# Second tile's softmax ahead of layer 1, with its probabilities split in two

### Which function is being tuned?

```python
def _attn_ref(q, kv, w_sr):            # q (1, 12288, 128), kv (1, 384, 32, 128), w_sr (128, 128)
    r = 4
    kv_pool = kv.reshape(B, H // r, r, W // r, r, C).mean(axis=(2, 4))
    kv_flat = kv_pool.reshape(B, -1, C) @ w_sr          # 768 keys
    k = v = kv_flat
    s = 1.0 / np.sqrt(C) * (q @ k.transpose(0, 2, 1))
    s = s - s.max(-1, keepdims=True)
    a = np.exp(s)
    a /= a.sum(-1, keepdims=True) + 1e-09
    return a @ v

def _moe_ref(x, w_in, w_out):          # w_in (128, 2048), w_out (2048, 128)
    h = x @ w_in
    g = np.where(h >= 1, h, np.where(h <= -1, 0.0, (h + 1) ** 2 / 4.0))
    return g @ w_out

def _moe2_ref(x, w_in, w_out):
    h = x @ w_in
    g = h * (1.0 / (1.0 + np.exp(-1.702 * h)))
    return g @ w_out

out = _moe2_ref(_moe_ref(_attn_ref(q, kv, w_sr), w_in1, w_out1), w_in2, w_out2)
```

### What does the change do?

Only the ramp is changed. Three chunks and then one chunk of the first 512 keys are projected separately (PARTS); tile 2's first two score chunks come ahead of tile 0's subtraction of the maximum. Tile 1's maximum is made in two parts and spread by a matmul in tile 0's values instead of through DRAM; VectorE adds it to the first pair from PSUM, and GpSimd to the other two pairs from a copy in key_max. ScalarE takes the exponentials ahead of and among the first units. GpSimd then splits the probabilities into second_probs, and tile 1's values are three passes a chunk in place of one plain product. Its splits of w_in2 and w_out2 (m = 2, 3) move behind that. second_probs lies where s_sb lies. Tile 2's maximum is copied to the PSUM bank ps_y2, and VectorE subtracts it from there (third_shift). The third query tile is loaded ahead of the weights.

```diff
-    POOL_GROUPS = (0, 3, 6, 9)
+    POOL_GROUPS = (0, 2, 6, 8)
+    PARTS = ((0, 3), (3, 4), (4, 6))
...
+        with ExitStack() as ramp:
+            second_probs = sb(ramp, "second_probs", [P, 2, KC, T], F32R)
         s_sb = sb(ctx, "s_sb", [P, 2, KC, T])
...
+            def second_shift(p):                                   # GpSimd
+                pool.wait_ge(second_max_copied, 1)
+                pool.wait_ge(shifted, p)
+                pair = s_keys(1, 1, slice(2 * p, 2 * p + 2))
+                nc.gpsimd.tensor_tensor(pair, pair, key_max[:, :].unsqueeze(1).to_broadcast([P, 2, T]),
+                                        ALU.add).then_inc(shifted, 1)
...
+            def split_second_probs(p):
+                chunks = slice(2 * p, 2 * p + 2)
+                probs = s_keys(1, 1, chunks)
+                if p == 0:
+                    pool.wait_ge(pv_done, KC)
+                    pool.wait_ge(second_exp_left, 1)
+                pool.wait_ge(exp_done, PAIRS + p + 1)
+                nc.gpsimd.tensor_copy(second_probs[:, 0, chunks, :], probs).then_inc(second_probs_hi, 1)
+                pool.wait_ge(second_probs_hi, p + 1)
+                pool.wait_ge(part_sum_done, p + 1)
+                lower(second_probs[:, 1, chunks, :], probs, second_probs[:, 0, chunks, :]).then_inc(second_probs_lo, 1)
...
+            k_lower(0)
+            q_lower(2, q2_lo[:, :], q2_sb[:, :], q2_hi[:, :])
             w_upper(0, 0)
             pool.wait_ge(max_masked, 1)
             w_lower(0, 0)
-            pool.wait_ge(k_copied, 2)
-            pool.wait_ge(k_hi_done, 2)
-            lower(k_lo[:, :], k_sb[:, :], k_hi[:, :]).then_inc(k_lo_done, 1)
-            q_lower(2, q2_lo[:, :], q2_sb[:, :], q2_hi[:, :])
+            k_lower(1)
             w_upper(0, 1)
-            pool.wait_ge(o_left_scaled, QUADS // 2)
+            second_shift(1)
+            second_shift(2)
             w_lower(0, 1)
-            w_upper(2, 0)
-            w_upper(2, 1)
-            w_lower(2, 0)
-            w_lower(2, 1)
-            pool.wait_ge(shifted, PAIRS)
-            w_upper(3, 0)
-            w_upper(3, 1)
-            q_lower(3, q_lo[:, :], q_sb[:, 1, :], q_hi[:, :])
-            w_lower(3, 0)
-            w_lower(3, 1)
-            pool.wait_ge(v_hi_done, 1)
-            lower(v_lo[:, :, :], v_sb[:, :, 0:C], v_hi[:, :, :]).then_inc(v_lo_done, 1)
+            v_lower()
+            for p in range(PAIRS):
+                split_second_probs(p)
+                if p == 1:
+                    q_lower(3, q_lo[:, :], q_sb[:, 1, :], q_hi[:, :])
+            for m in (2, 3):
+                w_upper(m, 0)
+                w_upper(m, 1)
+                w_lower(m, 0)
+                w_lower(m, 1)
             w_upper(1, 0)
...
                 for b in range(QUADS):                             # TensorE, first_values
+                    if c == KC - 2 and b == QUADS // 2:
+                        pe.wait_ge(max_masked, 2)
+                        nc.tensor.matmul(ps_second_max(), minus_ones[:, :], spread[:, :], start=True,
+                                         stop=True).then_inc(second_max_spread, 1)
...
+                if is_number(t, 1):                                # value_chunk
+                    if c % 2 == 0:
+                        pe.wait_ge(second_probs_lo, c // 2 + 1)
+                    three_passes(ps_o(t), v_hi[:, c, :], v_lo[:, c, :], second_probs[:, 0, c, :],
+                                 second_probs[:, 1, c, :], start=(c == 0), stop=(c == KC - 1)).then_inc(pv_done, 1)
+                    return
...
-            whole_scores(0, 3)
             project_v(0)
             project_k(0)
+            whole_scores(0, 3)
             whole_scores(1, 3)
-            whole_scores(0, 4)
-            whole_scores(0, 5)
-            whole_scores(1, 4)
-            whole_scores(1, 5)
             project_v(1)
             project_k(1)
+            whole_scores(0, 4)
+            whole_scores(1, 4)
+            whole_scores(0, 5)
+            whole_scores(1, 5)
+            score_chunk(2, 0)
+            project_v(2)
+            project_k(2)
+            score_chunk(2, 1)
             subtract_maximum()
             for c in range(KC):
                 first_values(c)
-            score_chunk(2, 0)
-            score_chunk(2, 1)
+            score_chunk(2, 2)
+            score_chunk(2, 3)
             first_inputs()
-            score_chunk(2, 2)
+            score_chunk(2, 4)
             step(2, 0, 2)
-            score_chunk(2, 3)
-            pe.wait_ge(s_early, KC + 2)
+            score_chunk(2, 5)
+            pe.wait_ge(s_early, KC + 4)
             step(2, 0, 3)
-            score_chunk(2, 4)
-            pe.wait_ge(s_early, KC + 3)
+            pe.wait_ge(s_early, KC + 5)
             step(2, 0, 4)
             step(2, 0, 5)
-            score_chunk(2, 5)
...
             copy(v_hi[:, :, :], v_sb[:, :, 0:C]).then_inc(v_hi_done, 1)     # ScalarE
+            copy_second_maximum()
             scale_right()
+            exponential_second_half(0)
             act.wait_ge(x_turned, 2)
             copy(x_hi[:, 0, 2 * P:T], ps_x_turned(1)).then_inc(x_hi_done, 1)
+            exponential_second_half(1)
             step(2, 0, 2)
-            act.wait_ge(s_early, KC + 4)
+            exponential(1, 1, 1)
             step(2, 0, 3)
-            exponential(1, 1, 0)
-            evacuate_chunk(2, 0, 4)
+            act.wait_ge(s_early, KC + 5)
+            evacuate_chunk(2, 0, 5)
             step(2, 0, 4)
-            exponential(1, 1, 1)
+            exponential(1, 1, 2)
             step(2, 0, 5)
-            exponential(1, 1, 2)
-            evacuate_chunk(2, 0, 5)
...
             fold_maximum(0)                                        # VectorE
-            spread_first_maximum()
-            for p in range(PAIRS):
-                maximum(1, 1, p)
+            mask_maximum(0)
+            dve.wait_ge(s_early, KC + 1)
+            third_evacuate(1)
+            maximum(1, 1, 1)
+            maximum(1, 1, 2)
             fold_maximum(1)
+            mask_maximum(1)
+            second_shift()
             scale_left()
             split_first()
-            dve.wait_ge(s_early, KC)
-            for c in range(4):
+            for c in range(2, KC - 1):
                 third_evacuate(c)
+            add_keys(1, 1, 0)
             unit_full(2, 2)
-            shift(1, 1, 0)
+            add_keys(1, 1, 1)
             unit_full(2, 3)
             maximum(2, 0, 0)
-            shift(1, 1, 1)
-            shift(1, 1, 2)
             unit_full(2, 4)
-            add_keys(1, 1, 0)
+            add_keys(1, 1, 2)
             unit_full(2, 5)
-            add_keys(1, 1, 1)
-            add_keys(1, 1, 2)
+            invert(1)
+            maximum(2, 0, 1)
             unit_full(2, 6)
-            invert(1)
-            unit_full(2, 7)
...
```

More of the change, by code:

```diff
@@ L149, in ps_s @@
             if is_number(t, 2):
-                return ps_y2[:, :] if c >= 3 else ps_ring[:, (0, 0, 2)[c], c % 2 * T:(c % 2 + 1) * T]
+                if c < 2 or c == KC - 1:
+                    return (ps_y1 if c < 2 else ps_y2)[:, :]
+                return ps_ring[:, 0 if c < 4 else 2, c % 2 * T:(c % 2 + 1) * T]
             if is_number(t, 3):
@@ L167, in s_keys, with ps_second_max @@
             return s_third[:, chunks, :] if is_number(t, 2) else s_sb[:, slot, chunks, :]
+        def ps_second_max():
+            return ps_ring[:, 1, T:2 * T]
         def spread_keys_max(t):
@@ L226, in encoder_kernel @@
         max_spread = sem("max_spread")
+        third_max_banked = sem("third_max_banked")
         row_split = sem("row_split")
@@ L231, in encoder_kernel @@
         first_chunk_max = sem("first_chunk_max")
+        second_left_max = sem("second_left_max")
+        second_max_spread = sem("second_max_spread")
+        second_max_copied = sem("second_max_copied")
+        second_exp_left = sem("second_exp_left")
         first_eps = sem("first_eps")
@@ L252, in encoder_kernel @@
         pt_lo_last = sem("pt_lo_last")
+        second_probs_hi = sem("second_probs_hi")
+        second_probs_lo = sem("second_probs_lo")
         pv_done = sem("pv_done")
@@ L373, in spread_max @@
             def spread_max(t):
-                sp.wait_ge(max_turned_done, t)
-                at_least(sp, max_spread, (t - 1) * 16)
+                sp.wait_ge(max_turned_done, t - 1)
+                at_least(sp, max_spread, (t - 2) * 16)
                 sp.dma_start(max_row, max_turned[0:QB, :]).then_inc(max_stored, 16)
-                sp.wait_ge(max_stored, t * 16)
+                sp.wait_ge(max_stored, (t - 1) * 16)
                 if not is_number(t, 3):
@@ L456, in q_upper_and_lower, with k_lower @@
                 q_lower(t, q_lo[:, :], q_sb[:, slot, :], q_hi[:, :])
+            def k_lower(b):
+                keys = slice(FIRST_KEYS, NK) if b else slice(0, FIRST_KEYS)
+                pool.wait_ge(k_copied, b + 1)
+                pool.wait_ge(k_hi_done, b + 1)
```

(127 more changed lines are left out.)

33 lines of the change are left out of this document (17 added, 16 removed).

### What does the profiler show before the change?

The page is one execution under the profiler, slowest core; times in us unless marked ns, Lnnn a source line. Parts: engine busy times, 40 slices in busy tenths (PEclk is TensorE's granted clock), DMA queues, the critical chain, the costliest instruction groups (busy, mean ns, idle before and its releaser), DMA issues.

```text
span 1272.7 us, 17056 instructions
## 1 busy us (share of the span) xinstructions
PE 1264.3 (99%) x5512; PEld 1029.1 (81%) x5512; DVE 991.2 (78%) x1134; ACT 1003.5 (79%) x1070; POOL 1122.5 (88%) x481
## 2 busy tenths in 40 slices
PE   8999999999999999999999999999999999999999
PEld 4667888888888888888888888888888888888887
DVE  6897877967878779687796797877968778667784
ACT  3687788887787887878888778788787888788676
POOL 5758999999999999999999999999999999989440
PEclk9999999999999999999999999999999999999999
DMA  9100100100001001000010000000100000000000
GB/s 352 39 25 12 31 17 17 34 17 17 17 17 33 17 17 28 7 32 17 17 33 17 17 17 17 33 17 17 30 6 30 17 17 26 9 17 18 1 8 17
DMA packets 18402, 35.72 MB, mean 28 GB/s; under 512 B 3264, under 2 KB 3648, under 8 KB 18112
## 3 DMA queue, kind: packets, MB, share of 16 engines
q1 hardware_dynamic: 18080, 35.10, 8.5%
q10 hardware_dynamic: 288, 0.20, 0.0%
HBM read 28.90 MB, written 6.39 MB: 28 GB/s over the span
## 4 chain that ended last, share of the span: by engine, by line
PE 98%; DMA 1%; DVE 0%; POOL 0%; SPq 0%; issue 0%; ACT 0%; DVEq 0%
PE ps_ring L554 18%; PE ps_ring L556 18%; PE ps_ring L555 18%; PE ps_y L700 13%; PE ps_y L699 13%; PE ps_y L705 13%; PE ps_y L730 1%; DMA kv_sb<-in_kv_t 1%; PE ps_ring L581 0%; PE ps_two L651 0%; PE ps_y L679 0%; PE ps_ring L679 0%; PE ps_y L581 0%; POOL kv_sb L439 0%; PE ps_ring L631 0%; SPq L353 0%
## 5 line engine op out<-in xcount | busy, mean ns | idle before, releaser
L446 POOL TENSOR_TENSOR g_lo<-g,g_hi 128x1024 fp32r<-128x1024 f32 x351 | 899.0, 2594 | 80.5 <-DVE g L1301 75.6
L1292 DVE SCALAR_TENSOR_TENSOR g_hi<-g,ps_ring 128x1024 fp32r<-128x1024 f32 x182 | 221.8, 1219 | 136.3 <-ACT g L1065 136.3
L1046 ACT ACTIVATE g<-ps_ring 128x1024 f32<-128x1024 f32 x191 | 196.2, 1027 | 165.1 <-PE ps_ring L556 163.5
L700 PE MATMUL ps_y<-g_hi,w_lo 128*128 128x512 f32 x746 | 290.2, 389 | 0.0
L699 PE MATMUL ps_y<-g_hi,w_hi 128*128 128x512 f32 x746 | 290.2, 389 | 0.0
L705 PE MATMUL ps_y<-g_lo,w_hi 128*128 128x512 f32 x746 | 229.6, 389 | 0.0
L1301 DVE SCALAR_TENSOR_TENSOR g<-g,ps_ring 128x1024 f32<-128x1024 f32 x186 | 225.6, 1213 | 0.0
L1065 ACT ACTIVATE g<-g 128x1024 f32<-128x1024 f32 x186 | 197.8, 1064 | 5.2
L1048 ACT ACTIVATE g_hi<-ps_ring 128x1024 fp32r<-128x1024 f32 x191 | 194.8, 1020 | 3.6 <-PE ps_y L705 3.6
L1060 ACT ACTIVATE g<-ps_ring 128x1024 f32<-128x1024 f32 x186 | 191.9, 1032 | 1.6 <-PE ps_ring L556 1.6
L699 PEld LDWEIGHTS ps_y<-g_hi,w_hi 128*128 128x128 f32 x746 | 140.1, 188 | 29.1
(11 more groups left out here) (166 smaller groups left out, 1710.8 us busy)
## 6 DMA issues: line engine op xcount, KB each, us to landing
q_sb<-in_q_t SPq DMA_DIRECT2D x24, 256.0 KB, 3.7
kv_sb<-in_kv_t SPq DMA_DIRECT2D x12, 512.0 KB, 9.4
inv_sum<-inv_row SPq DMA_DIRECT2D x23, 256.0 KB, 3.3
out_t<-y_sb SPq DMA_DIRECT2D x23, 256.0 KB, 3.6
key_max<-max_row SPq DMA_DIRECT2D x22, 256.0 KB, 3.5
w_raw<-in_moe_w_in SPq DMA_DIRECT2D x2, 1024.0 KB, 17.9
max_row<-max_turned SPq DMA_DIRECT2D x23, 2.0 KB, 1.3
inv_row<-inv_turned SPq DMA_DIRECT2D x23, 2.0 KB, 1.3
```

Source lines behind the costliest of these rows:

```text
L446: return nc.gpsimd.tensor_tensor(dst, src, upper.bitcast(F32), ALU.subtract)
L700: nc.tensor.matmul(dst[:, :], w_lo[:, f], r_hi[:, cols], start=False, stop=False)
L1046: nc.scalar.activation(g2[:, slot, :], ps_h2(it, k), ACT.Gelu_apprx_sigmoid).then_inc(g2_done, 1)
L1292: nc.vector.scalar_tensor_tensor(out=g1_hi[:, uu % 2, :], in0=g1[:, uu % 2, :], scalar=1.0, in1=ps_h1(it, k), op0=ALU.min, op1=ALU.max).th ...
```

### How fast was the old version?

| | us |
|---|---|
| median of 3 runs | 1273.85 |
| lowest, highest | 1273.38, 1275.10 |
| profiled execution | 1274.49 |
| its span in the trace | 1272.7 |

### Faster or slower?

The change made the kernel slower by a fifth of a per cent, where 1.1 us less had been forecast.

The account below looks back on a forecast made before the run. TensorE was taken to bound the first 60 us, where the change acts; -1.5 - 1.0 + 0.4 + 0.3 + 0.7 = -1.1 us gave 1272.7 us, range 1270.8 to 1274.8 us.

Parts of the forecast that it names:

- TensorE is the bound in the first 60 us, and 1.5 us are gained ahead of the first subtraction.: First 60 us: TensorE runs almost without gaps; two score chunks of tile 2 moved ahead of the first maximum's subtraction gain 1.5 us.
- the half microsecond that had been allowed: First maximum's subtraction, at 27.48 us before: it should start between 0.5 us earlier and 0.3 us later.
- VectorE's last window sums, expected to end no earlier: Ahead of the first subtraction: VectorE's last window sums, done at 22.83 us before, wait for data and should not end later.
- The extra maximum pass, the smaller projections and VectorE's new addition were to give back 0.7 us.: First 60 us: extra maximum pass and smaller projections give back 0.4 us, VectorE's addition ahead of the scaling perhaps 0.3.
- Eighteen split passes in place of twelve plain ones save 1.0 us.: Tile 1's values: twelve plain passes take 5.14 us, eighteen split passes 4.1 us, 1.0 us less.
- GpSimd's chain ends near 56 us and TensorE waits 0.7 us for the last pair.: Tile 1's values: GpSimd's 20.6 us from about 35.3 us; TensorE reaches chunk 4 near 55.3 us and waits 0.7.
- The feared stretching of this chain to 5 us more: Tile 1's values: GpSimd's chain stretches beside VectorE's, wait 5.7 us, kernel 1277.7 us; chance of slower by over 0.2%: 0.10.
- After it the loop is bound by the same TensorE passes, and nothing there gives this back.: Behind the first 60 us: the loop stays bound by the same TensorE passes, so the whole 1.1 us gain remains.
- A rival named beforehand, a fall in the first 25 us: Start of the kernel after, named before its second trace: clock falls while window sums are awaited; no chance given.

### Why was the prediction wrong?

The main cause first. The kernel became slower because tile 3's maximum and shift, on VectorE, did not move forward when TensorE's work did, and the shift ran beside a GpSimd operation that made it longer. TensorE reached its next layer-1 product at 78.2 us, 1.95 us earlier than before, and waited 2.27 us for a unit of VectorE queued behind the two shifts of tile 3, so it went on at 80.67 us, 0.28 us later than before in the first trace of each kernel (about 1.5 us later by an estimate from the spans of all executions). In two of the three traces with such a wait its clock then fell to 1.2 GHz for about 3.4 us, which cost 1.6 us more; a mean clock of 0.999 in 9 of the 22 executions of after fits that. With GpSimd kept away from the shifts and the fold of the maximum put back in its old place, the wait was gone, the clock stayed, and the kernel took 1273.02 us in place of 1276.6 (before on the same chips: 1273.85 and 1273.70). From there to the end all seven traces take the same 1192.3 to 1192.5 us, apart from that 1.6, so no other loss is hidden behind it.

Point by point:

- **TensorE is the bound in the first 60 us, and 1.5 us are gained ahead of the first subtraction.** The mechanism is right, the size is right only within the spread of the traces. In the first trace of after the subtraction began at 26.53 us in place of 27.48, which is earlier than the half microsecond that had been allowed, and two more score chunks lay ahead of it, 1.4 us of work: 2.3 us gained. In its second trace it began at 27.62 us, which leaves 1.3. VectorE's last window sums, expected to end no earlier, ended 1.1 us earlier. The extra maximum pass, the smaller projections and VectorE's new addition were to give back 0.7 us. The layer-1 product ahead of tile 1's values began 1.54 us earlier (50.80 against 52.34), so 0.8 of the 2.3 was given back.
- **Eighteen split passes in place of twelve plain ones save 1.0 us.** Right. From that product to the second pass of tile 3's scores the trace has 7.10 us before and 6.73 after. The 6.73 hold a wait of about 0.5 us, so the passes saved 0.9.
- **GpSimd's chain ends near 56 us and TensorE waits 0.7 us for the last pair.** Right. It ended at 55.75 us (53.36 + 2.39), and TensorE waited 0.36 us for it. The feared stretching of this chain to 5 us more did not occur.
- **"After it the loop is bound by the same TensorE passes, and nothing there gives this back."** This is the step that failed. Between the place where the gain was made and the loop lies iteration 3 of the ramp. It was counted as TensorE's, whose digits of busy time are nines there. In both traces of the kernel before, though, TensorE goes on at 80 us within 0.05 us of the end of VectorE's unit (80.34 and 80.39; 80.06 and 80.11): VectorE was as late as TensorE to a fifth of a microsecond. The two shifts ahead of that unit followed TensorE's own results (through ScalarE's y_hi and VectorE's y_lo), but tile 3's maximum, on its way through DRAM, had landed only 1.1 us before they used it, and 0.4 us in the second trace. So a gain of TensorE passed this place up to that much and no further, unless the fold of the maximum moved forward too. It did not: it began at 69.72 us against 69.57. VectorE did begin the stretch 1.95 us earlier, and used that up. Its first operation there, x_lo, took 1.64 us in place of 0.69, beside GpSimd's w_lo, which the change had moved there, and the fold had been put behind one more shift and one more unit, with one maximum fewer ahead, 1.1 us in all. No run took the stretch of x_lo away; that part is read from the traces alone.
- **No term for GpSimd beside VectorE's shifts.** GpSimd's w_lo of 2.4 us began at 74.90 us and ran beside the first 1.27 us of the first of the two shifts, which took 2.35 us in place of 1.49; the two took 3.48 in place of 2.63. By itself neither cause explains the wait. With the fold early alone (and ScalarE's exponentials in their old order with it) the shifts began at 74.61 us and took 4.91 us, and the time stayed at 1276.56. With GpSimd held back alone they took 2.36 us and the wait fell to 1.04 us, the time to 1274.25. With both, the shifts ended at 77.14 us (74.43 + 2.71) and the view of waits had none left there.
- **No term for the clock.** The two traces of long executions have the granted clock at 0.5 right behind a wait of 2.24 or 2.12 us. The trace with a wait of 1.04 us, the trace without one, and one trace with a wait of 2.27 us have it at 1.00. The change thus cost more than the wait that it made. A rival named beforehand, a fall in the first 25 us, did not occur in the second trace of after, whose clock is 1.00 between 10 and 20 us.

The 1.1 us that had been forecast are close to what the kernel with both edits shows against before, 0.8 us by the medians, though the interval of its ratio (0.9984 to 1.0002) leaves it open whether it is faster at all. The closeness is in part luck: at 78 us the first traces of after and before are 1.95 us apart, not 1.1, and single traces of one kernel differ by up to 1.1 us.

### What carries over to other kernels?

Before a gain made early is carried to the end of the sum, look for the next places where the bounding engine is released by another one, and how much slack each has: compare the end of the other engine's operation with the start of the next pass, even where the view of waits lists nothing. A gap of two tenths of a microsecond in a row of nines was the only sign here. Then ask what the other engine's work there waits for, and how long before its use each input landed: the maximum's 0.4 to 1.1 us was all that could pass. When one engine's queue is rearranged, follow each result that goes on a long path (here a maximum through DRAM, 4.9 us from the store's start at 71.14 to the shift at 76.00) and keep it ahead of what can wait. And look at what GpSimd does in the microseconds of a VectorE operation on the path.

### What did the runs show of the hardware?

**VectorE beside GpSimd.** Tile 3's shift, a tensor_tensor with both inputs in SBUF, took 1.2 us where GpSimd was idle (two in 2.36 us). Where GpSimd's w_lo, also a tensor_tensor from SBUF, was already running, the shift stood nearly still until w_lo was done. It took 1.49 us with w_lo beside it for 0.41, 1.79 with 0.71, 2.35 with 1.27, and 3.40 with 2.34. What it took above 1.21 is in all four the time that the two ran together, less 0.13 to 0.15 us. The other way round, a w_lo that began while a shift was running took 3.38 us in place of 2.4. Tile 2's shift with its maximum in PSUM did not stretch: in after's trace it took 1.20 us in the middle of two w_lo of GpSimd.

```profile
64.86 4.76 POOL L459 TENSOR_TENSOR w_lo<-w_raw,w_hi 128x1024 fp32r<-128x1024 f32 x2
...
67.46 1.20 DVE L1334 TENSOR_TENSOR s_third<-s_third,ps_y 128x1024 f32<-128x1024 f32 x1
```

The Trainium skill, page "SBUF — State Buffer", section "Who interferes with whom", states that "A DVE instruction with two SBUF inputs contends with a GpSimd instruction that reads SBUF", while one with at most one SBUF input does not, outside the modes that use both ports. By that rule, the traces agree: 1.2 against up to 3.40 us for the shift from SBUF, 1.20 for the one from PSUM.

**TensorE's clock.** After a wait of 2.1 to 2.3 us, behind some 50 us (28 to 78 us) in which the view of waits has nothing above 0.4 us, the granted clock was halved from 2.4 to 1.2 GHz in two of three traces, and passes stood 0.43 us apart in place of 0.23 until about 3.4 us later. It did not fall in every execution: the mean clock is 0.999 in 9 of the 22 and 7 of the 11 executions of after, and in 7 of the 10 with the fold put back alone. The kernel with a wait of 1.04 us had a mean clock of 1.000 in all ten executions, and the one with no wait there in all eleven.
